# Sorted token ids by one transfer a tile, low parts waited for later, and a smaller first piece of rows

## The chip, the cores and the metric

One core of one Trainium2 chip runs the whole program. The metric is the device time of one execution in microseconds. TensorE (PE) multiplies; VectorE (DVE), ScalarE (ACT) and GpSimd (POOL) do the elementwise work; SyncE (SP) issues most of the DMAs, POOL the indirect ones. All DMAs of the core run on the same 16 DMA engines.

## The reference

Three stages follow one another on 3072 tokens of 384 numbers.

```
y = linear_attention(r, k, v, w, u)            # 4 x 8 heads, 768 steps, 48 wide
x = y as (3072, 384)

logits = x @ w_gate;  e = argmax(logits)       # each token goes to one of 8 experts
scale  = softmax(logits)[e] * sigmoid(x @ w_output_gate)[e]
x[token] = scale * (relu(x @ w1[e]) @ w2[e])   # w1[e] 384 x 1024, w2[e] 1024 x 384

out = relu(x @ w_in) ** 2 @ w_out              # w_in 384 x 2048, w_out 2048 x 384
```

## The kernel before

Attention runs in pairs of heads and leaves its rows in DRAM (`x_rows`), with the gates' logits on the chip. Then comes `routing`: VectorE finds each token's expert and its place in that expert's list. Experts are worked in tiles of 448 tokens (SLOTS), each of four parts (SUB) of 128, 128, 128 and 64 rows. VectorE writes one-hot rows (`in_row`, `rows_of`, line 909) in four pieces of six token tiles each, and TensorE multiplies them by numbers: first only for the ids of tile 0 (line 1057), then for all tables (line 1065). Line 933 writes tile 0's `gather_ids`, POOL gathers its rows (line 770). `finish_tables` (line 971) writes the other ids and scales on VectorE, among them `scatter_ids`: for each row of each part, which token it is.

All products are made of float32r in three passes: high part by high part, low by high, high by low (PASSES). A high part is a rounded copy (ScalarE or POOL), a low part the difference (VectorE or POOL).

`experts_and_dense` has one tile function for each engine, run over the tiles of all experts by `tiles`. With these inputs every expert has one tile, so there are eight. `first=2` writes the first two experts out ahead of the loop; TensorE's own call has `first=0`. In one tile:
- TensorE does h = x W1 in eight blocks f (line 1363, passes outermost, then k), after a wait for all of W1, and y = h W2 in three blocks c (line 1382, passes innermost); before c = 0 and c = 1 it transposes the next tile's rows (line 1343).
- ScalarE copies the next expert's W1 high parts (line 1444), evicts h (line 1450) and between f = 3 and 7 scales the next tile's gathered rows part by part (line 1424), in order, so that a late part holds up the evictions behind it.
- VectorE makes low parts (lines 1521, 1527, 1501), copies the tile's four columns of `scatter_ids` to `scatter_now` (line 1533, after a wait for the id stores of the tile before), evicts y to `y_sb` (line 1538), and copies the gather ids and scales of the tile after next.
- POOL prepares W2 (lines 1281, 1283), then gathers the rows of the tile after next (line 770). In expert 0 it also prepares expert 0's W2 (line 1265).
- SP loads the weights of the expert after next (line 762), W2 after POOL's part, W1 after VectorE's; after the tile it stores `y_sb` to `y_columns` (line 1226) and the ids to `sorted_ids`, by two DMAs of single four-byte numbers, 384 and 64 (lines 1228 and 1231).

Tokens that pad a tile's end are overwritten by the next tile's, so stores of one kind must land in order.

The dense stage has six blocks of 512 tokens. TensorE waits for the low part of the block's y (for block 0 made by POOL, line 1296; for the others by VectorE), then makes h in 16 blocks f (line 1398, k outermost and passes innermost) and the output (line 1408). `out_ids` is loaded from `sorted_ids` once, and POOL scatters the output rows by it.

Of the kernel before, what the change touches and what calls it, by code (L numbers as in the profile page):

```python
# [7 lines left out]
I32 = mybir.dt.int32  # L8
# [3 lines left out]
P = 128  # L12
# [738 lines left out]
DENSE = 512  # L751
HALF_W = KX * F1
PIECES = (KX, KX)
PIECE = HALF_W // PIECES[0]

# [19 lines left out]
def routing(nc, ctx, block, sem, lgp, rows_ready, token_row, w1, w2, x_dram, x_stored, stage, W0, meta, meta_ready, needed_ready,  # L775
            gather_ids, scatter_ids, scales, scale_now, scale_ready, w_ready, stage_loaded, xg, x_loaded, raw, raw_loaded, rows_scaled):

# [45 lines left out]
    spread_ready, tabled = sem("spread_ready"), sem("tabled")  # L823
    ids_ready, hi_ready = sem("ids_ready"), sem("hi_ready")

    QUARTER = TILES // 4

    at = {}
# [17 lines left out]
    def _(dve):  # L846
# [60 lines left out]
        def rows_of(q):  # L907
            some, shape = slice(q * QUARTER, (q + 1) * QUARTER), [P, QUARTER, P]
            vec.tensor_tensor(in_row[:, some], over(row[:, some], shape), each(rows[:], shape), ALU.is_equal).then_inc(row_ready, 1)
# [10 lines left out]
        vec.tensor_tensor(first_numbers[:], in_part[:, :, the_first], over(token[:], [P, TILES, SUB]), ALU.mult).then_inc(first_ready, 1)  # L920
        for q in range(4):
            rows_of(q)
# [48 lines left out]
    def finish_tables(dve):  # L971

        vec = nc.vector

        def link(ins):
            n[0] += 1
            ins.then_inc(step, 1)
            dve.wait_ge(step, n[0])

        the_rest, by_kind = slice(SUB, PARTS), kT[:].rearrange("p (o k) -> p o k", o=1).to_broadcast(by_expert)  # L980
        link(vec.tensor_copy(found[:, the_rest], tab_ps[:, GATES + 2 * REST:GATES + 3 * REST]))
        vec.tensor_scalar(gather_ids[:, the_rest], found[:, the_rest], -1.0, 0.0, ALU.add, ALU.max)
        link(vec.tensor_scalar(empty[:], found[:], 0.0, NO_TOKEN + 1.0, ALU.is_equal, ALU.mult))
        vec.scalar_tensor_tensor(out=scatter_ids[:], in0=found[:], scalar=-1.0, in1=empty[:], op0=ALU.add, op1=ALU.add)
        link(vec.tensor_copy(scales[:, the_rest], tab_ps[:, GATES:GATES + REST]))
        link(vec.tensor_tensor(scales[:, the_rest], scales[:, the_rest], tab_ps[:, GATES + REST:GATES + 2 * REST], ALU.add))


        link(vec.tensor_scalar(left[:], tokens[:, 0:E], -1.0, float(DENSE), ALU.mult, ALU.add))
        link(vec.tensor_tensor(fits[:], over(left[:], by_expert), by_kind, ALU.is_gt))  # L990
        link(vec.tensor_tensor(fits[:], fits[:], used[:], ALU.mult))
        link(vec.tensor_reduce(needed[:], fits[:], AX.XY, ALU.add))
        vec.tensor_copy(meta[:, 3 * E:3 * E + 1], needed[0:1, :]).then_inc(needed_ready, 1)

    @block.sync
# [11 lines left out]
    def _(pool):  # L1007
# [3 lines left out]
        nc.gpsimd.memset(tokens[:, 0:1], 0.0)  # L1011
        nc.gpsimd.memset(gather_ids[:], 0)
        nc.gpsimd.memset(scales[:], 0.0)
        for t, pattern, base in ((rank[:], [[1, E]], -E), (kT[:], [[SLOTS, MAX_PER_EXPERT]], 0), (rows[:], [[1, P]], 0),
# [16 lines left out]
    def _(pe):  # L1031
# [22 lines left out]
        for t in range(TILES):  # L1054
            if t % QUARTER == 0:
                pe.wait_ge(row_ready, t // QUARTER + 1)
            ins = pe.matmul(first_ps[:, 0:SUB], in_row[:, t, :], first_numbers[:, t], start=(t == 0), stop=(t == TILES - 1))
# [35 lines left out]

    return finish_tables


def experts_and_dense(nc, ctx, block, sem, ident, w1, w2, w_in, w_out, x_dram, y_dram, id_dram, out, stage, W, meta, meta_ready,
                      needed_ready, gather_ids, scatter_ids, scales, scale_now, scale_ready, w_ready, stage_loaded, x_loaded,
                      h, xT, xg, y_sb, g, finish_tables, raw, raw_loaded, rows_scaled):

# [5 lines left out]

    gather_now, scatter_now = sb("gather_now", [P, SUB], I32), sb("scatter_now", [P, SUB], I32)
    yb = sb("yb", [P, KX, DENSE])
# [24 lines left out]
    y_stored, ids_stored = sem("y_stored"), sem("ids_stored")  # L1133
    gather_ready, scatter_ready = sem("gather_ready"), sem("scatter_ready")
    w_hi, w2_hi = sem("w_hi"), sem("w2_hi")
# [11 lines left out]
    R_AHEAD, G_AHEAD, O_AHEAD = BANKS, 2, 2  # L1147
    ID_STORES = 2 * 16
    W_OUT_PIECES = 12
# [51 lines left out]
    def _(sp):  # L1201
        sp.wait_ge(meta_ready, 1)
        sp.sem_inc(y_stored, S_AHEAD)
        sp.sem_inc(ids_stored, S_AHEAD)

# [13 lines left out]
        def tile(b, e, at, g):  # L1219
            at = nc.s_assert_within(at, 0, N_TOK, skip_runtime_bounds_check_because="no tile begins beyond the last token")  # L1220
            sp.wait_ge(scatter_ready, g + 1)
            sp.sem_inc(carrier, 1)

            sp.wait_ge(y_out, (g + 1) * KX)
            sp.sem_inc(carrier, 1)
            sp.dma_start(y_dram[:, bass.ds(at, SLOTS)].rearrange("(k p) t -> p k t", p=P), y_sb[:]).then_inc(y_stored, 16)
            whole = SUB - 1
            sp.dma_start(id_dram[bass.ds(at, whole * P), :].rearrange("(i p) o -> p i o", p=P),
                         scatter_now[:, 0:whole].rearrange("p (i o) -> p i o", o=1),
                         allow_slow_non_contiguous=True).then_inc(ids_stored, 16)  # L1230
            sp.dma_start(id_dram[bass.ds(at + whole * P, PART_ROWS[whole]), :], scatter_now[0:PART_ROWS[whole], whole:]).then_inc(ids_stored, 16)

        tiles(sp, tile, before=prepare, peeled=True, first=2)

        sp.wait_ge(ids_stored, S_AHEAD + tiles_of_all(sp) * ID_STORES)
        sp.sem_inc(carrier, 1)
# [88 lines left out]
    def _(pe):  # L1325
# [24 lines left out]
        def weights(b, e, t0):  # L1350
            pe.wait_ge(w_ready[0], (e + 1) * PIECES[0])
            pe.sem_inc(carrier, 1)

        def tile(b, e, at, g):
            pe.wait_ge(xt_hi, (g + 1) * HALVES)
            for f in range(NF1):
                pe.wait_ge(h_lo, g * NF1 + max(f - BANKS + 1, 0) + H_AHEAD)
                for q, (wp, xp) in enumerate(PASSES):
                    if f == 0 and q == 2:
                        pe.wait_ge(xt_lo, (g + 1) * HALVES)  # L1360
# [25 lines left out]
        pe.wait_ge(meta_ready, 1)  # L1386
        tiles(pe, tile, before=weights)

# [3 lines left out]
        def dense(m, last):  # L1392
            pe.wait_ge(yt_lo, m + 1)
            for f in range(NF2):
                pe.wait_ge(relu_ready, m * NF2 + f + 1)
                for k in range(KX):
                    for i, (wp, yp) in enumerate(PASSES):
                        ins = pe.matmul(h_ps[f % BANKS][:], w_in_of[wp][:, f // NF1, k, f % NF1 * P:(f % NF1 + 1) * P], yT[yp][:, k, :],  # L1398
# [94 lines left out]
    def _(dve):  # L1493
# [18 lines left out]
        next_gather(1)  # L1512
        next_scale(1)

        def prepare(b, e, t0):
# [8 lines left out]
        def tile(b, e, at, g):  # L1524
# [5 lines left out]

            dve.wait_ge(ids_stored, S_AHEAD + g * ID_STORES)
            dve.sem_inc(carrier, 1)
            nc.vector.tensor_copy(scatter_now[:], scatter_ids[:, bass.ds(g * SUB, SUB)]).then_inc(scatter_ready, 1)
            dve.wait_ge(y_stored, S_AHEAD + g * 16)
# [43 lines left out]

def program(nc, rkw, vs, gates, consts, w1, w2, w_in, w_out, x_dram, y_dram, id_dram, out):
    with ExitStack() as ctx:  # L1580
# [17 lines left out]
        meta_ready, needed_ready, raw_loaded = sem("meta_ready"), sem("needed_ready"), sem("raw_loaded")  # L1598
        rows_scaled = sem("rows_scaled")
        block = ctx.enter_context(nc.Block())  # L1600

        with ExitStack() as routed:
# [3 lines left out]
            gather_ids = other_end("gather_ids", [P, PARTS + AHEAD * SUB], I32)  # L1606
            scatter_ids = other_end("scatter_ids", [P, PARTS], I32)
            scales = other_end("scales", [P, PARTS + AHEAD * SUB])
            tables = (meta, meta_ready, needed_ready, gather_ids, scatter_ids, scales, scale_now, scale_ready, w_ready, stage_loaded)
            with nc.sbuf_tensor("lgp", [P, N_PAIRS * GROUPS, 2 * E], F32, side="right") as lgp:  # L1610
# [4 lines left out]
                with ExitStack() as aliased:  # L1615
# [9 lines left out]
                    with ExitStack() as phase:  # L1625
                        finish_tables = routing(nc, phase, block, sem, lgp, rows_ready, token_row, w1, w2, x_dram, x_stored, stage, W0, *tables, xg,
                                                x_loaded, raw, raw_loaded, rows_scaled)

                g = [sb(f"g{i}", [P, NF2, DENSE], F32R) for i in range(2)]
            W = (W0, sb("W1", [P, 2, 2 * HALF_W], F32R))  # L1630
            with ExitStack() as phase:
                experts_and_dense(nc, phase, block, sem, ident, w1, w2, w_in, w_out, x_dram, y_dram, id_dram, out, stage, W, *tables, x_loaded,
                                  h, xT, xg, y_sb, g, finish_tables, raw, raw_loaded, rows_scaled)

# [68 lines left out]
```

## Time and profile before

| | |
|---|---|
| time of 3 runs | median 898.89 us (897.95 to 901.04) |
| the profiled execution's own time | 902.04 us |
| span of its trace | 900.3 us, mean TensorE clock 0.989 |
| TensorE matmul busy | 857.4 us (95%) |
| VectorE, ScalarE, POOL busy | 481.7 us, 380.8 us, 159.2 us |
| by stages, in the trace | attention to about 216 us, routing to 243, experts to 497, dense to the end |
| DMA | 99.34 MB in 47263 packets, 13984 of them under 512 B |

The span runs from the first to the last instruction of one profiled execution; the 1.74 us between it and the execution's time lie around it. Busy times of different engines overlap. A clock of 1 is TensorE at 2.4 GHz, 0.5 at 1.2 GHz. A busy matmul row is pipelined work: its mean duration is longer than the pace at which such products follow one another.

### The profile page before, as it was taken

Reading aid. Unit: us, or ns where it says so; the run is one execution under the profiler, and the core shown is the slowest. Engines: PE = TensorE matmul, PEld = TensorE weight load, DVE = VectorE, ACT = ScalarE, POOL = GpSimd, SP = SyncE. Lnnn points to the kernel's source line nnn. Section 1 sums busy time; section 2 is a strip of 40 time slices with the busy share of each in tenths; the row PEclk is TensorE's granted clock in tenths of the full one; section 3 lists DMA queues with packets and bytes.
Section 4 is the critical chain, followed back from the end, with each engine's and each line's share of the span. In section 5 each row is a group of like instructions: output and inputs, shape, how many; then the busy total and the mean of one; then the engine's idle time right before and its main releaser. Section 6 shows DMA issues by size and latency. Waiting matters only on the chain.

```text
span 900.3 us, 26385 instructions
## 1 busy us (share of the span) xinstructions
PE 857.4 (95%) x10769; PEld 778.6 (86%) x10770; DVE 481.7 (54%) x888; ACT 380.8 (42%) x735; POOL 159.2 (18%) x114
## 2 busy tenths in 40 slices
PE   5789999998898999999999999999999999999997
PEld 4679888886797999999999789899899899899897
DVE  6679999999943334324342770550550640640630
ACT  4457777787432324324423650540530530530620
POOL 1000000000278254344525101001000001001001
PEclk9889999999999999999999999999999999999999
DMA  7247777773337556556557310010010010000000
GB/s 297 83 187 259 249 256 253 261 283 99 102 121 154 179 157 131 120 165 170 96 167 198 73 36 27 9 35 26 9 41 20 9 44 17 9 9 26 1 9 27
DMA packets 47263, 99.34 MB, mean 110 GB/s; under 512 B 13984, under 2 KB 34112, under 8 KB 43264
## 3 DMA queue, kind: packets, MB, share of 16 engines
q1 hardware_dynamic: 42320, 86.15, 30.8%
q0 software_dynamic: 3936, 11.60, 4.3%
q10 hardware_dynamic: 976, 1.18, 0.4%
q8 instruction: 18, 0.29, 0.2%
q14 instruction: 13, 0.11, 0.0%
HBM read 83.97 MB, written 14.96 MB: 110 GB/s over the span
## 4 chain that ended last, share of the span: by engine, by line
PE 70%; DVE 11%; issue 6%; DMA 6%; POOL 2%; SPq 1%; ACT 0%; POOLq 0%; DVEq 0%; ACTq 0%
PE y_banks L1408 22%; PE h_banks L1398 22%; PE y_banks L1382 11%; PE h_banks L1363 10%; DMA x_rows<-xs 3%; DVE A L652 2%; PE yt L321 2%; DVE St L662 2%; DVE K L638 1%; DMA xg<-x_rows,gather_now 1%; DVE T L584 1%; PE xt_ps L1343 1%; DVE RK L609 1%; DMA stage<-in_w 1%; POOL xg L770 1%
## 5 line engine op out<-in xcount | busy, mean ns | idle before, releaser
L1408 PE MATMUL y_banks<-W,g 128*128 128x384 f32 x1152 | 200.8, 334 | 0.0
L1408 PEld LDWEIGHTS y_banks<-W,g 128*128 128x128 f32 x1152 | 200.0, 188 | 0.5
L1398 PE MATMUL h_banks<-yT,W 128*128 128x512 f32 x864 | 198.9, 392 | 0.7 <-POOL yT L1296 0.7
L1398 PEld LDWEIGHTS h_banks<-yT,W 128*128 128x128 f32 x864 | 162.1, 188 | 36.1 <-issue 1.0
L1477 ACT ACTIVATE relu<-h_banks 128x512 f32<-128x512 f32 x96 | 57.4, 598 | 235.1 <-PE h_banks L1398 235.1
L1382 PE MATMUL y_banks<-h,W 128*128 128x448 f32 x576 | 123.1, 371 | 0.0
L1363 PE MATMUL h_banks<-xT,W 128*128 128x448 f32 x576 | 119.8, 367 | 1.5 <-DVE W L957 1.5
L1363 PEld LDWEIGHTS h_banks<-xT,W 128*128 128x128 f32 x576 | 108.0, 188 | 12.0 <-issue 1.9
L1382 PEld LDWEIGHTS y_banks<-h,W 128*128 128x128 f32 x576 | 107.9, 190 | 9.8
L1556 DVE TENSOR_TENSOR relu<-relu 128x512 f32<-128x512 f32 x96 | 66.6, 694 | 68.1 <-ACT g L1481 67.7
L1574 DVE COPY stage<-y_banks 128x384 f32<-128x384 f32 x24 | 13.4, 558 | 164.9 <-PE y_banks L1408 164.9
L1313 POOL DMA_INDIRECT out<-stage,ids_now x24 | 23.4, 977 | 344.2 <-DVE stage L1574 336.5
L1563 DVE TENSOR_TENSOR g<-relu,g 128x512 fp32r<-128x512 f32 x96 | 66.4, 692 | 3.5 <-DVE relu L1556 0.3
L1527 DVE SCALAR_TENSOR_TENSOR h<-h_banks,h 128x448 fp32r<-128x448 f32 x64 | 38.3, 621 | 52.3 <-ACT h L1450 52.3
L1481 ACT ACTIVATE g<-relu 128x512 fp32r<-128x512 f32 x96 | 60.7, 632 | 3.4
L1538 DVE COPY y_sb<-y_banks 128x448 f32<-128x448 f32 x24 | 15.0, 625 | 84.9 <-PE y_banks L1382 84.9
L652 DVE TENSOR_TENSOR A<-sc,masks 128x768 f32<-128x768 f32 (+1 forms) x71 | 53.7, 757 | 7.9 <-PE yt L321 4.0
L1283 POOL TENSOR_TENSOR W<-stage,W 128x3072 fp32r<-128x3072 f32 x8 | 54.5, 6808 | 1.2 <-POOL W L1281 1.1
L321 PE MATMUL yt<-A,V 64*48 64x64 f32 (+1 forms) x2688 | 52.1, 230 | 2.7 <-issue 2.7
L1450 ACT ACTIVATE h<-h_banks 128x448 fp32r<-128x448 f32 x64 | 34.7, 542 | 46.4 <-PE h_banks L1363 45.1
L321 PEld LDWEIGHTS yt<-A,V 64*48 64x48 f32 x2688 | 47.7, 124 | 4.9 <-issue 4.9
L770 POOL DMA_INDIRECT xg<-x_rows,gather_now x36 | 36.4, 1010 | 73.0 <-DVE gather_now L1504 64.7
(173 smaller groups left out, 956.0 us busy)
## 6 DMA issues: line engine op xcount, KB each, us to landing
stage<-in_w SPq DMA_DIRECT2D x15, 1536.0 KB, 7.7
V<-in_vs SPq DMA_DIRECT2D x16, 1296.0 KB, 8.2
RK<-in_rkw SPq DMA_DIRECT2D x15, 1160.0 KB, 5.2
y_columns<-y_sb SPq DMA_DIRECT2D x8, 672.0 KB, 3.6
x_rows<-xs SPq DMA_DIRECT2D x32, 144.0 KB, 7.1
yb<-y_columns SPq DMA_DIRECT2D x5, 768.0 KB
stage<-in_w_in SPq DMA_DIRECT2D x2, 1536.0 KB, 8.6
stage<-in_w_out SPq DMA_DIRECT2D x2, 1536.0 KB, 7.7
```

The source lines that it names most:

```text
L321: ins = pe.matmul(y, V[p.s][half(g), at:at + D], a, start=(l == 0 and c == 0), stop=False, skip_group_check=True)
L652: ins = nc.vector.tensor_tensor(unit(p.s, l, cols), src, m, ALU.mult)
L770: nc.gpsimd.indirect_dma_start(out=xg[rows, i, :], out_offset=None, in_=x_dram, in_offset=bass.IndirectOffsetOnAxis(ap=ids[rows, i:i + 1], ...
L1283: nc.gpsimd.tensor_tensor(new[:, 1], staged, new[:, 0].bitcast(F32), ALU.subtract).then_inc(w_ready[1], PIECES[1])
L1363: ins = pe.matmul(h_ps[f % BANKS][:, 0:SLOTS], w1_of(b, wp)[:, k, f * P:(f + 1) * P], xT[xp][:, k, :], start=(k == 0 and q == 0), stop=(k ...
L1382: ins = pe.matmul(y_ps[c % 2][:, 0:SLOTS], w2_of(b, wp)[:, f, c * P:(c + 1) * P], h[hp][:, f, :], start=(f == 0 and q == 0), stop=(f == NF ...
L1398: ins = pe.matmul(h_ps[f % BANKS][:], w_in_of[wp][:, f // NF1, k, f % NF1 * P:(f % NF1 + 1) * P], yT[yp][:, k, :], start=(k == 0 and i == ...
L1408: ins = pe.matmul(y_ps[s % 2][:, 0:X], g[gp][:, f, s * P:(s + 1) * P], w_out_of[wp][:, f, :], start=(f == 0 and i == 0), stop=(f == NF2 - ...
L1477: nc.scalar.activation(r[f % 2][:], h_ps[f % BANKS][:], ACT.Relu).then_inc(relu_ready, 1)
L1481: nc.scalar.activation(g[0][:, f, :], r[f % 2][:], ACT.Square).then_inc(g_hi, 1)
L1556: nc.vector.tensor_tensor(r[f % 2][:], r[f % 2][:], r[f % 2][:], ALU.mult).then_inc(squared, 1)
L1563: nc.vector.tensor_tensor(g[1][:, f, :], r[f % 2][:], g[0][:, f, :].bitcast(F32), ALU.subtract).then_inc(g_lo, 1)
```

## The change

- `scatter_ids` becomes 64 columns wide (PARTS is 56, the rest is zeroed), and is transposed once in 32 x 32 blocks on VectorE, in two instructions (`turn_ids`), right after the tables are finished and the next gather's ids and scales are copied. SP writes the transposed ids by four DMAs to a table in DRAM, `ids_by_part`, 128 ids for each part. After each tile one DMA copies 448 ids from the table to `sorted_ids`, DRAM to DRAM, after a wait for the id transfer of the tile before. `scatter_now`, its copy and its semaphore are gone.
- TensorE begins expert 0 when W1's high part is there, and waits for the low part before the second pass of its first block. Its first two experts are written out ahead of the loop, as on the other engines.
- A dense block begins when the high part of y is there; the low part is waited for before the third pass of the first block f. The passes are outermost, k innermost.
- The one-hot rows come in five pieces, of 2, 4, 6, 6 and 6 token tiles.

```diff
@@ -750,6 +750,8 @@
 HALF_W = KX * F1
+
+TURNED = 32
 PIECES = (KX, KX)
...
@@ -821,9 +823,11 @@
     spread_ready, tabled = sem("spread_ready"), sem("tabled")
-    ids_ready, hi_ready = sem("ids_ready"), sem("hi_ready")
+    ids_ready = sem("ids_ready")
     QUARTER = TILES // 4
+
+    ROWS = (0, 2, QUARTER, 2 * QUARTER, 3 * QUARTER, TILES)
...
@@ -905,7 +909,7 @@
         def rows_of(q):
-            some, shape = slice(q * QUARTER, (q + 1) * QUARTER), [P, QUARTER, P]
+            some, shape = slice(ROWS[q], ROWS[q + 1]), [P, ROWS[q + 1] - ROWS[q], P]
             vec.tensor_tensor(in_row[:, some], over(row[:, some], shape), each(rows[:], shape), ALU.is_equal).then_inc(row_ready, 1)
...
@@ -918,7 +922,7 @@
         vec.tensor_tensor(first_numbers[:], in_part[:, :, the_first], over(token[:], [P, TILES, SUB]), ALU.mult).then_inc(first_ready, 1)
-        for q in range(4):
+        for q in range(len(ROWS) - 1):
             rows_of(q)
...
@@ -981,7 +985,7 @@
         link(vec.tensor_scalar(empty[:], found[:], 0.0, NO_TOKEN + 1.0, ALU.is_equal, ALU.mult))
-        vec.scalar_tensor_tensor(out=scatter_ids[:], in0=found[:], scalar=-1.0, in1=empty[:], op0=ALU.add, op1=ALU.add)
+        link(vec.scalar_tensor_tensor(out=scatter_ids[:, 0:PARTS], in0=found[:], scalar=-1.0, in1=empty[:], op0=ALU.add, op1=ALU.add))
         link(vec.tensor_copy(scales[:, the_rest], tab_ps[:, GATES:GATES + REST]))
...
@@ -991,6 +995,12 @@
         vec.tensor_copy(meta[:, 3 * E:3 * E + 1], needed[0:1, :]).then_inc(needed_ready, 1)
+
+    def turn_ids(dve):
+
+        for i in range(2):
+            some = slice(i * TURNED, (i + 1) * TURNED)
+            nc.vector.transpose(turned_ids[:, some], scatter_ids[:, some]).then_inc(ids_turned, 1)
...
@@ -1010,6 +1020,7 @@
         nc.gpsimd.memset(gather_ids[:], 0)
+        nc.gpsimd.memset(scatter_ids[:, PARTS:], 0)
         nc.gpsimd.memset(scales[:], 0.0)
...
@@ -1052,8 +1063,8 @@
         for t in range(TILES):
-            if t % QUARTER == 0:
-                pe.wait_ge(row_ready, t // QUARTER + 1)
+            if t in ROWS:
+                pe.wait_ge(row_ready, ROWS.index(t) + 1)
             ins = pe.matmul(first_ps[:, 0:SUB], in_row[:, t, :], first_numbers[:, t], start=(t == 0), stop=(t == TILES - 1))
...
@@ -1131,7 +1142,7 @@
     y_stored, ids_stored = sem("y_stored"), sem("ids_stored")
-    gather_ready, scatter_ready = sem("gather_ready"), sem("scatter_ready")
+    gather_ready = sem("gather_ready")
     w_hi, w2_hi = sem("w_hi"), sem("w2_hi")
...
@@ -1145,7 +1156,8 @@
     R_AHEAD, G_AHEAD, O_AHEAD = BANKS, 2, 2
-    ID_STORES = 2 * 16
+
+    ID_AHEAD = P // TURNED * 16
     W_OUT_PIECES = 12
...
@@ -1201,7 +1213,6 @@
         sp.sem_inc(y_stored, S_AHEAD)
-        sp.sem_inc(ids_stored, S_AHEAD)
...
@@ -1218,21 +1229,24 @@
             at = nc.s_assert_within(at, 0, N_TOK, skip_runtime_bounds_check_because="no tile begins beyond the last token")
-            sp.wait_ge(scatter_ready, g + 1)
-            sp.sem_inc(carrier, 1)
...
             sp.dma_start(y_dram[:, bass.ds(at, SLOTS)].rearrange("(k p) t -> p k t", p=P), y_sb[:]).then_inc(y_stored, 16)
-            whole = SUB - 1
-            sp.dma_start(id_dram[bass.ds(at, whole * P), :].rearrange("(i p) o -> p i o", p=P),
-                         scatter_now[:, 0:whole].rearrange("p (i o) -> p i o", o=1),
-                         allow_slow_non_contiguous=True).then_inc(ids_stored, 16)
-            sp.dma_start(id_dram[bass.ds(at + whole * P, PART_ROWS[whole]), :], scatter_now[0:PART_ROWS[whole], whole:]).then_inc(ids_stored, 16)
+
+            sp.wait_ge(ids_stored, ID_AHEAD + g * 16)
+            sp.sem_inc(carrier, 1)
+            sp.dma_start(id_dram[bass.ds(at, SLOTS), :].rearrange("(x t) o -> x (t o)", x=1),
+                         id_table[bass.ds(g * SUB * P, SLOTS), :].rearrange("(x t) o -> x (t o)", x=1)).then_inc(ids_stored, 16)
+
+        sp.wait_ge(ids_turned, 2)
+        table = id_table.rearrange("(i c q t) o -> q c i (t o)", i=2, q=P // TURNED, t=TURNED)
+        for q in range(P // TURNED):
+            sp.dma_start(table[q], turned_ids[q * TURNED:(q + 1) * TURNED, :].rearrange("c (i t) -> c i t", i=2)).then_inc(ids_stored, 16)
...
-        sp.wait_ge(ids_stored, S_AHEAD + tiles_of_all(sp) * ID_STORES)
+        sp.wait_ge(ids_stored, ID_AHEAD + tiles_of_all(sp) * 16)
         sp.sem_inc(carrier, 1)
...
@@ -1348,7 +1362,10 @@
         def weights(b, e, t0):
-            pe.wait_ge(w_ready[0], (e + 1) * PIECES[0])
+            if isinstance(e, int) and e == 0:
+                pe.wait_ge(hi_ready, KX)
+            else:
+                pe.wait_ge(w_ready[0], (e + 1) * PIECES[0])
             pe.sem_inc(carrier, 1)
...
@@ -1356,6 +1373,9 @@
                 for q, (wp, xp) in enumerate(PASSES):
+                    if isinstance(e, int) and e == 0 and f == 0 and q == 1:
+                        pe.wait_ge(w_ready[0], PIECES[0])
+                        pe.sem_inc(carrier, 1)
                     if f == 0 and q == 2:
...
@@ -1384,17 +1404,20 @@
         pe.wait_ge(meta_ready, 1)
-        tiles(pe, tile, before=weights)
+        tiles(pe, tile, before=weights, first=2)
...
         def dense(m, last):
-            pe.wait_ge(yt_lo, m + 1)
+            pe.wait_ge(yt_hi, m + 1)
             for f in range(NF2):
                 pe.wait_ge(relu_ready, m * NF2 + f + 1)
-                for k in range(KX):
-                    for i, (wp, yp) in enumerate(PASSES):
+                for i, (wp, yp) in enumerate(PASSES):
+                    if f == 0 and i == 2:
+                        pe.wait_ge(yt_lo, m + 1)
+                        pe.sem_inc(carrier, 1)
+                    for k in range(KX):
                         ins = pe.matmul(h_ps[f % BANKS][:], w_in_of[wp][:, f // NF1, k, f % NF1 * P:(f % NF1 + 1) * P], yT[yp][:, k, :],
...
@@ -1511,6 +1534,7 @@
         next_scale(1)
+        turn_ids(dve)
...
@@ -1528,9 +1552,6 @@
-            dve.wait_ge(ids_stored, S_AHEAD + g * ID_STORES)
-            dve.sem_inc(carrier, 1)
-            nc.vector.tensor_copy(scatter_now[:], scatter_ids[:, bass.ds(g * SUB, SUB)]).then_inc(scatter_ready, 1)
             dve.wait_ge(y_stored, S_AHEAD + g * 16)
...
@@ -1604,9 +1625,10 @@
             gather_ids = other_end("gather_ids", [P, PARTS + AHEAD * SUB], I32)
-            scatter_ids = other_end("scatter_ids", [P, PARTS], I32)
+            scatter_ids = other_end("scatter_ids", [P, 2 * TURNED], I32)
+            turned_ids = other_end("turned_ids", [P, 2 * TURNED], I32)
             scales = other_end("scales", [P, PARTS + AHEAD * SUB])
-            tables = (meta, meta_ready, needed_ready, gather_ids, scatter_ids, scales, scale_now, scale_ready, w_ready, stage_loaded)
+            tables = (meta, meta_ready, needed_ready, gather_ids, scatter_ids, turned_ids, ids_turned, scales, scale_now, scale_ready, w_ready, stage_loaded)
             with nc.sbuf_tensor("lgp", [P, N_PAIRS * GROUPS, 2 * E], F32, side="right") as lgp:
...
@@ -1697,6 +1719,7 @@
     id_dram = nc.dram_tensor("sorted_ids", (N_TOK + SLOTS, 1), I32, kind="Internal").ap()
+    id_table = nc.dram_tensor("ids_by_part", (2 * TURNED * P, 1), I32, kind="Internal").ap()
     out = nc.dram_tensor("out", (N_TOK, X), F32, kind="ExternalOutput").ap()
-    program(nc, *ins, x_dram, y_dram, id_dram, out)
+    program(nc, *ins, x_dram, y_dram, id_dram, id_table, out)
     return _run(nc, [arrays], core_ids=[0]).results[0]["out"]
...
```

## Rows read from the trace of the kernel before

**Rows 1.** Chain that ended last, in order of time: start us, us, what

```profile
341.18 14.87 PE h_banks L1363 x72
...
356.71 4.86 PE y_banks L1382 x24
...
362.22 10.11 PE y_banks L1382 x48
...
862.20 33.32 PE y_banks L1408 x192
```

**Rows 2.** Waits of all engines: engine line waited for: us in total, times, longest us

```profile
PE xt_ps L1343 <- ACT xg L1424: 4.0, 2, 3.3
...
PE h_banks L1398 <- POOL yT L1296: 0.7, 1, 0.7
```

**Rows 3.** Stretches: length, busy us (instructions) of PE, PEld, DVE, ACT, POOL, clock, DMA share, GB/s

```profile
274.53:310.14 35.61, 32.29 (x158) 29.44 (x156) 12.58 (x19) 10.52 (x17) 21.18 (x11) 0.95 0.75 191
...
341.02:372.33 31.31, 31.31 (x158) 28.38 (x157) 12.03 (x19) 10.65 (x17) 13.38 (x6) 1.00 0.60 145
```

**Rows 4.** Timeline 262 to 312 us: start us, us, engine line operation [idle before, releaser]

```profile
277.01 1.82 POOL L770 DMA_INDIRECT xg<-x_rows,gather_now  x1
...
279.13 1.92 POOL L770 DMA_INDIRECT xg<-x_rows,gather_now  x1 [0.30 <-issue]
...
280.11 0.61 SPq L1231 DMA_DIRECT2D sorted_ids<-scatter_now  x1
...
282.68 12.81 SPq L762 DMA_DIRECT2D stage<-in_w  x2
...
285.01 0.62 ACT L1424 ACTIVATE xg<-xg,scale_now 128x384 f32<-128x384 f32 x1 [2.44 <-DMA xg<-x_rows,gather_now]
...
292.18 0.61 ACT L1424 ACTIVATE xg<-xg,scale_now 128x384 f32<-128x384 f32 x1 [6.12 <-DMA xg<-x_rows,gather_now]
...
292.94 0.87 PE L1343 MATMUL xt_ps<-fixed,xg 128*128 128x128 f32 x3 [3.32 <-ACT xg L1424]
```

**Rows 5.** DMA issues of 276 to 283 us: KB each, median us to landing

```profile
xg<-x_rows,gather_now POOLq DMA_INDIRECT x4, 12.2
...
sorted_ids<-scatter_now SPq DMA_DIRECT2D x1, 0.2 KB, 14.8
```

**Rows 6.** DMA issues of 310 to 314 us

```profile
y_columns<-y_sb SPq DMA_DIRECT2D x1, 672.0 KB, 3.4
...
sorted_ids<-scatter_now SPq DMA_DIRECT2D x1, 0.2 KB, 8.9
```

**Rows 7.** Stretches, columns as in rows 3

```profile
244.00:248.00 4.00, 4.00 (x21) 3.64 (x20) 2.51 (x14) 3.24 (x5) 0.49 (x1) 1.00 0.92 332
...
287.00:292.00 5.00, 2.62 (x15) 2.17 (x13) 0.00 (x0) 0.00 (x0) 4.85 (x2) 1.00 1.31 98
...
316.00:322.00 6.00, 6.00 (x31) 5.55 (x31) 2.65 (x6) 3.17 (x7) 5.85 (x2) 1.00 0.48 18
```

**Rows 8.** Timeline 212 to 262 us, routing's one-hot rows and first ids

```profile
226.85 3.56 DVE L909 TENSOR_TENSOR in_row<-c_row,rows 128x768 fp32r<-128x768 f32 x4
...
231.47 0.16 DVE L933 TENSOR_SCALAR gather_ids<-first_ps 128x4 int32<-128x4 f32 x1
```

**Rows 9.** Timelines that hold 243 to 258 us

```profile
243.47 15.12 PE L1363 MATMUL h_banks<-xT,W 128*128 128x448 f32 x72 [1.50 <-DVE W L957]
...
246.63 0.15 DVE L1507 COPY scale_now<-scales 128x4 f32<-128x4 f32 x1
...
250.35 1.15 DVE L1527 SCALAR_TENSOR_TENSOR h<-h_banks,h 128x448 fp32r<-128x448 f32 x2
...
251.02 7.19 PEld L1363 LDWEIGHTS h_banks<-xT,W 128*128 128x128 f32 x36 [0.24 <-issue]
```

**Rows 10.** Timeline of PE, 26 to 60 us

```profile
51.73 0.37 PE L263 MATMUL sc<-R,K 48*64 48x64 f32 x2 [3.51 <-issue]
```

**Rows 11.** Timeline 478 to 515 us

```profile
494.01 3.48 POOL L1296 TENSOR_TENSOR yT<-yb,yT 128x1536 fp32r<-128x1536 f32 x1
```

More of the change, by code:

```diff
@@ L775, in routing @@
 def routing(nc, ctx, block, sem, lgp, rows_ready, token_row, w1, w2, x_dram, x_stored, stage, W0, meta, meta_ready, needed_ready,
-            gather_ids, scatter_ids, scales, scale_now, scale_ready, w_ready, stage_loaded, xg, x_loaded, raw, raw_loaded, rows_scaled):
+            gather_ids, scatter_ids, turned_ids, ids_turned, scales, scale_now, scale_ready, w_ready, stage_loaded, xg, x_loaded, raw, raw_loaded, rows_scaled, hi_ready):
     def sb(name, shape, dt=F32):
@@ L1092, in _, with experts_and_dense @@
                 ins.then_inc(numbers_ready[0], 1)
[L1094 to L1099, printed above, removed]
+    return finish_tables, turn_ids
+def experts_and_dense(nc, ctx, block, sem, ident, w1, w2, w_in, w_out, x_dram, y_dram, id_dram, id_table, out, stage, W, meta, meta_ready,
+                      needed_ready, gather_ids, scatter_ids, turned_ids, ids_turned, scales, scale_now, scale_ready, w_ready, stage_loaded, x_loaded,
+                      h, xT, xg, y_sb, g, finish_tables, turn_ids, raw, raw_loaded, rows_scaled, hi_ready):
     def sb(name, shape, dt=F32):
         return ctx.enter_context(nc.sbuf_tensor(name, shape, dt))
-    gather_now, scatter_now = sb("gather_now", [P, SUB], I32), sb("scatter_now", [P, SUB], I32)
+    gather_now = sb("gather_now", [P, SUB], I32)
     yb = sb("yb", [P, KX, DENSE])
@@ L1576, in _, with program @@
         all_blocks(dve, dense, peeled=1)
-def program(nc, rkw, vs, gates, consts, w1, w2, w_in, w_out, x_dram, y_dram, id_dram, out):
+def program(nc, rkw, vs, gates, consts, w1, w2, w_in, w_out, x_dram, y_dram, id_dram, id_table, out):
     with ExitStack() as ctx:
@@ L1598, in program @@
         meta_ready, needed_ready, raw_loaded = sem("meta_ready"), sem("needed_ready"), sem("raw_loaded")
-        rows_scaled = sem("rows_scaled")
+        rows_scaled, ids_turned, hi_ready = sem("rows_scaled"), sem("ids_turned"), sem("hi_ready")
         block = ctx.enter_context(nc.Block())
@@ L1625, in program @@
                     with ExitStack() as phase:
-                        finish_tables = routing(nc, phase, block, sem, lgp, rows_ready, token_row, w1, w2, x_dram, x_stored, stage, W0, *tables, xg,
-                                                x_loaded, raw, raw_loaded, rows_scaled)
+                        finish_tables, turn_ids = routing(nc, phase, block, sem, lgp, rows_ready, token_row, w1, w2, x_dram, x_stored, stage, W0, *tables, xg,
+                                                x_loaded, raw, raw_loaded, rows_scaled, hi_ready)
                 g = [sb(f"g{i}", [P, NF2, DENSE], F32R) for i in range(2)]
@@ L1631, in program @@
             with ExitStack() as phase:
-                experts_and_dense(nc, phase, block, sem, ident, w1, w2, w_in, w_out, x_dram, y_dram, id_dram, out, stage, W, *tables, x_loaded,
-                                  h, xT, xg, y_sb, g, finish_tables, raw, raw_loaded, rows_scaled)
+                experts_and_dense(nc, phase, block, sem, ident, w1, w2, w_in, w_out, x_dram, y_dram, id_dram, id_table, out, stage, W, *tables, x_loaded,
+                                  h, xT, xg, y_sb, g, finish_tables, turn_ids, raw, raw_loaded, rows_scaled, hi_ready)
 def tokens_of(bits):
```

## The prediction

> **What bounds the kernel.** I read the chain that ended last first. From the third expert to the end it is TensorE alone: an expert tile is 14.87 us of first products, 4.86 and 10.11 us of second products and twelve short transposes, and the last dense block ends the program with 33.32 us of products [rows 1]. Nothing that another engine does there costs time unless TensorE waits for it. So the second view is the list of waits: from the hand-over to the experts onwards TensorE waits for transposed rows (3.3 us at once, behind ScalarE's scaling), and 0.7 us for POOL's low part of yT [rows 2]. The third view is a table of two tiles: expert 1's tile spans 35.61 us at a mean clock of 0.95, an undisturbed one 31.31 [rows 3]; by the chain (transposes of 0.66, 0.65 us are the other pieces) a steady tile is 31.15. Expert 1's tile thus holds 35.61 - 31.15 = 4.46 us that no other has: a wait of 3.32 us, and TensorE at the lower of its two clock levels just after it.
>
> What causes it is in the timeline [rows 4]. The rows for tile 2 are gathered by four indirect DMAs from 277.01 us on. The first is scaled by ScalarE at 285.01, the second only at 292.18, and at 292.94 TensorE gets what it wanted at 292.94 - 3.32 = 289.62. The gather was issued at 279.13 and landed 12.2 us after, the median of the tile's four; the second id store beside it took 14.8 [rows 5]. One tile on, with no gather near, the y store (672 KB) lands in 3.4 us, but the small id store, 64 numbers, in 8.9 [rows 6]. And the DMA engines: while a weight load runs alone they move 332 GB/s at a share of 0.92; in 287 to 292 they are fully busy and move 98, and in 316 to 322, again behind the id stores, 18 GB/s [rows 7]. So 448 four-byte writes per tile choke the DMA engines for 5 to 6 us, in every tile; only in expert 1's tile is something urgent in flight then, because its gather starts late (POOL had to finish a weight part first).
>
> **The change, part by part.**
>
> (a) *Ids by one transfer from a table.* It takes away 448 four-byte writes, one SP issue and one VectorE copy a tile. On VectorE the copy is hidden behind TensorE, so nothing. On the DMA engines the choke of 5 to 6 us goes. What then limits the second gather? A load of 1536 KB and the store of 672 KB are before or beside it. The load's 1.57 MB, the store's 0.69 and the gathers' own 0.69 at the 332 GB/s of [rows 7] are 2.95 / 0.332 = 8.9 us; from some 278.3, when the load's data begin, until 287.2. TensorE wants it, scaled in 0.61 us, at 289.62, so there are nearly 2 us to spare. I take the whole stall as gone: -4.46. Bounds: 0 if the gather is as late as now, -4.46 if all goes.
> The next load of w1 is issued at 282.68, behind the second id store that ends at 280.11 + 0.61; with one id transfer fewer it comes about 1.1 us sooner (0.61 and the issue gap), and presses on the gather's last packets. This is the chief risk, priced below.
> The rule of the Trainium skill, page "DMA: Bandwidth & Descriptors", section "Specifications", is that a write below 512 B is a read-modify-write. The rows agree for four bytes (18 GB/s); by the rule the y store's 1792 B runs are harmless, and the table's 128 B runs are not. The same page, section "Queues, rings and completion order", says a DMA's semaphore write lands only after all earlier writes of that DMA engine, of whatever queue; by it a gather's landing waits for the id writes too, which is the 12.2 us, and the whole 4.46 us would go with them.
> The table itself: four DMAs of 64 runs of 128 B, once. SP is past the w2 load of expert 1 (near 260) before it issues them, and next to nothing is on its queue until 277. SP waits for the transposed ids, ready near 247, long before. Cost 0; if 256 short writes choke as 448 do, 3.4 us, still inside the hole; without the hole up to that. The table's wait stands ahead of w2 of expert 2 alone, which goes out near 277, and the tile's wait for its previous id transfer has a tile's length of cover.
>
> (b) *VectorE's two transposes, one link.* They stand after the table's last copies (246.63) and before its work for expert 1's weights and tile 0's low parts of h. There VectorE is the bound: of its two low parts from 250.35, 1.15 us both, the first ends near 250.95, and TensorE goes on at 251.02 after 0.24 us of idleness [rows 9]. So what is added counts in full. No transpose is in the trace. From below: the pitch of the small copies, 0.07 us each, so 0.14 and nothing for the link; from above: four times the 0.15 us copy each, 1.2 us, and 0.15 for the link. I take 0.15 each and 0.1 for the link, near the small copies: +0.4.
>
> (c) *First piece of rows of two tiles.* TensorE starts the first table's products some 0.5 us earlier, but it then waits for later pieces: four pieces take 3.56 us from 226.85 [rows 8], a pitch of 0.87 each for 768 columns. The last piece ends the same time plus one more fixed cost, 0.87 - 768/960 = 0.07, and six products stand behind it either way. gather_ids is written at 231.47 [rows 8], 1.06 us after VectorE's last piece: six products and VectorE's own small steps both lie in that time, so little can be won by either. Cost +0.07, on VectorE's chain to 250.95; bounds -0.2 (a product and a wake-up) to +0.15 (a small copy's whole duration).
>
> (d) *TensorE begins expert 0 on the high parts.* It waits 1.50 us for the low part now [rows 9] and starts at 243.47. Three products of high parts can run before, 0.62 us, which is the most it can gain in its first step. But TensorE waits again at 251.02, so all of it is swallowed: 0, and what is late next is VectorE's low part of (b). Sum of (b), (c), (d): tile 0 ends 0.47 us later (bounds -0.1 to +1.5).
> Two experts are also written out ahead of TensorE's loop. Cost 0: bounds by the rival on code.
>
> (e) *Dense blocks: high part first, passes outermost.* TensorE now waits for POOL's low part, which runs 494.01 to 497.49 [rows 11]; the high part, from which it is made, is there before. The six products ahead of the low pass take 1.4 us, so the whole 0.67 us of wait goes [rows 2]. Later blocks' waits are hidden already. The order of passes: L1363 has passes outermost, 14.87 / 72 = 206.5 ns a product, L1382 innermost, (4.86 + 10.11) / 72 = 207.9 ns [rows 1]: equal within 1.4 ns, times 864 products +-1.2 us. I take 0.
>
> Sum: -4.46 + 0.47 - 0.67 = -4.66 us. Against the profiled execution, 902.04 us (span 900.3 and 1.74 around it), 897.4. But the median of the runs shown, 898.89, is 3.15 us below that execution, and its runs span 3.1 us. Either profiling costs that (then 898.89 - 4.66 = 894.2), or the stall, which hangs on which packets are caught in the choke, is that much shorter in the median run (4.46 - 3.15 = 1.31 left to gain; 898.89 - 1.31 - 0.20 = 897.4). Nothing shown tells these apart; I take the middle, 895.8.
>
> **Rivals.**
> *The gather stays late.* The w1 load, issued 1.1 us sooner and right behind the y store, takes the engines, and the second gather lands behind it. For it: in 287 to 292 the share of the engines is full, and a load is what stands in their queue. Against: they then move 98 GB/s where a load by itself moves 332 [rows 7], so it is not the load that fills them. The stall stays, whole or in part: 898.89 + 0.47 - 0.67 = 898.7, or 896.5 with half of it.
> *The y store chokes, not the ids; slower.* Then the choke begins 1.1 us earlier and catches also the first gather, scaled at 285.01 now. ScalarE then starts both scalings at 292.2, TensorE's wait grows by a scaling and an eviction (0.61 + 0.5): 898.7 + 1.1 = 899.8. It decides if the first gather lands after 289. Against: the y store lands in 3.4 us, before the ids [rows 6].
> *TensorE waits for its code.* In the first part of the program it stood still for 3.51 us without a releaser while a block of instructions was fetched [rows 10]. Three entries into new code (expert 0, expert 1, the loop) at that price are 10.5: 898.89 - 4.66 + 10.5 = 904.7; it loses from the second wait on. Against: a product of an expert is some 0.2 us long, so a block of code lasts far longer there, and the steady tiles leave no room for a gap [rows 3].
> *The change doesn't do what it says:* the DRAM-to-DRAM transfer is cut into four-byte pieces again and chokes as before: 898.7, as the first rival.
>
> **Chances.** Forecast 0.62; gather late 0.16; y store 0.08; code 0.06; cut into pieces 0.08. Within the forecast's own range, 893.5 to 897.6, the stall's unknown size decides. Range: from 894.2 less two thirds of the pass order's bound (0.8), 893.4, to 899.2, which takes in most of the late gathers and leaves the y store and the code out. A difference under 0.3% (2.7 us, so 896.2 to 901.6) can't be told from none. Faster: four fifths of the forecast (0.50) and a little of the half stall, 0.52; slower: the code and a little of the y store, 0.08; same 0.40.
>
> **What would show it.** (a) The second gather of tile 2 lands within 9 us, no wait of L1343 for ScalarE, clock 1.00 after expert 1's first products, expert 1's tile 31.2 us, and 250 GB/s or more right after each y store where 18 stood. (b) TensorE's pause near 251 grows to 0.5 us or more. (c) gather_ids written at 231.5. (d) TensorE's first product near 242.8. (e) no wait before the dense blocks. The prediction is wrong if the stall remains with the ids gone, if the runs without a profile never had it, or if TensorE shows pauses without a releaser in the experts.

## The result

The changed kernel takes 897.0 us in the median of 12 runs (894.57 to 902.09), the kernel before 900.88 (897.63 to 907.23, 12 runs): ratio 0.9958, 95% interval 0.9938 to 0.9979, so 0.4% faster: the difference of the medians is -3.9 us, and the interval reaches from -1.9 to -5.6. The forecast was 895.8 from 898.89, which is -3.1 us, and its sum was -4.66 us.

The profiled executions are 6.2 us apart in span (900.3 and 894.1). 2.4 us of that lie before routing, where the two kernels are the same; from 30 to 70 us of the trace the granted clock was 0.83 before and 0.91 after. Rows of the changed kernel, first the chain that ended last (start us, us, what), against [rows 1]:

```profile
273.05 14.60 PE h_banks L1383 x72
287.64 0.65 PE xt_ps L1357 x6
288.30 4.87 PE y_banks L1402 x24
...
334.45 14.60 PE h_banks L1383 x72
...
355.22 9.93 PE y_banks L1402 x48
...
554.82 33.60 PE h_banks L1421 x144
...
856.02 33.32 PE y_banks L1431 x192
```

Stretches of the changed kernel, columns as in [rows 3] and [rows 7]: expert 1's tile, then 6 us that begin 4.8 us after the issue of a y store, as the third of [rows 7] does:

```profile
272.88:303.58 30.70, 30.70 (x157) 28.23 (x156) 12.32 (x18) 10.42 (x17) 21.14 (x11) 1.00 0.66 222
...
309.50:315.50 6.00, 6.00 (x31) 5.57 (x30) 3.02 (x6) 3.17 (x7) 5.54 (x2) 1.00 0.73 259
```

TensorE never waits in that tile, and in the second stretch the DMA engines move 259 GB/s where they moved 18. The timeline, against [rows 4]:

```profile
275.17 1.82 POOL L772 DMA_INDIRECT xg<-x_rows,gather_now  x1
...
277.29 1.92 POOL L772 DMA_INDIRECT xg<-x_rows,gather_now  x1 [0.31 <-issue]
277.41 0.72 SPq L1239 DMA_DIRECT2D sorted_ids<-ids_by_part  x1
...
279.82 13.39 SPq L764 DMA_DIRECT2D stage<-in_w  x2
...
285.23 0.62 ACT L1447 ACTIVATE xg<-xg,scale_now 128x384 f32<-128x384 f32 x1 [1.29 <-DMA xg<-x_rows,gather_now]
...
287.48 0.81 PE L1357 MATMUL xt_ps<-fixed,xg 128*128 128x128 f32 x6
```

DMA issues of 275 to 282 us (median us to landing), against [rows 5], then of 303 to 308, against [rows 6]:

```profile
xg<-x_rows,gather_now POOLq DMA_INDIRECT x4, 7.0
```

```profile
y_columns<-y_sb SPq DMA_DIRECT2D x1, 672.0 KB, 3.7
sorted_ids<-ids_by_part SPq DMA_DIRECT2D x1, 1.8 KB, 3.0
```

The second gather is scaled 7.9 us after its issue, not 13.1 (both in expert 1's tile), and one tile on the id transfer lands in 3.0 us, where the small id store took 8.9. So the mechanism is there. But the chain also shows two things that the forecast did not have: a dense block's first products take 33.60 us and not 32.97, and an expert's 14.60 and not 14.87.

By stages, from the first product or operation of each (before, after, us):

```
from                                    to              before   after   difference
start                                   first sum       216.16   213.76  -2.40
first sum of the logits' halves         gather_ids       15.31    15.93  +0.62
gather_ids                              expert 0         12.00    11.59  -0.41
expert 0's tile                                          31.06    31.61  +0.55
expert 1's tile                                          35.61    30.70  -4.91
tiles 2 to 6                                            155.48   153.50  -1.98
tile 7 with the wait for the dense stage                 31.99    30.70  -1.29
dense, first products (6 blocks)                        197.92   201.59  +3.67
```

Without the first row these are -3.75 us, close to the -3.9 of the medians. But the trace of before is one with the slower pace in tiles 2 to 7, and the trace of the changed kernel is not; some 2.4 us of the difference are that pace, which the experiments below find in either kind of kernel.

### The profile page after: what moved, and what is told of

It is laid out like the page before. It is cut to its first block, busy times and chain, and to the rows that moved or that the text cites. A ratio compares the mean times of both kernels' runs of the same rounds, so it can differ in the third digit from the quotient of the medians.

```text
span 894.1 us, 26345 instructions
## 1 busy us (share of the span) xinstructions
PE 857.9 (96%) x10769; PEld 778.0 (87%) x10770; DVE 479.8 (54%) x883; ACT 380.8 (43%) x735; POOL 158.9 (18%) x115
## 4 chain that ended last, share of the span: by engine, by line
PE 76%; DVE 14%; issue 6%; DMA 1%; ACT 0%; SPq 0%; DVEq 0%; POOL 0%; ACTq 0%; POOLq 0%
PE h_banks L1421 23%; PE y_banks L1431 22%; PE y_banks L1402 13%; PE h_banks L1383 13%; DVE A L652 3%; DVE K L638 2%; DVE St L662 2%; DVE T L584 2%; DVE RK L609 1%; PE xt_ps L1357 1%; PE yt L321 1%; DMA x_rows<-xs 1%; DVE R L609 1%; PE ms L355 1%; PE sc L263 0%
## 5 line engine op out<-in xcount | busy, mean ns | idle before, releaser
L1421 PE MATMUL h_banks<-yT,W 128*128 128x512 f32 x864 | 202.6, 395 | 0.0
L1402 PE MATMUL y_banks<-h,W 128*128 128x448 f32 x576 | 120.9, 368 | 0.0
L1467 ACT CAST W<-stage 128x1024 fp32r<-128x1024 f32 x21 | 20.6, 1045 | 65.0 <-PE y_banks L1402 65.0
```

The costliest lines, as they stand in the source:

```text
L1402: ins = pe.matmul(y_ps[c % 2][:, 0:SLOTS], w2_of(b, wp)[:, f, c * P:(c + 1) * P], h[hp][:, f, :], start=(f == 0 and q == 0), stop=(f == NF ...
```

## The experiments

Each expectation stands as it was written before the run.

**The ids alone.** The kernel before with `turn_ids`, the table, the link and SP's one transfer a tile; rows in four pieces, TensorE's loop and the dense stage as before.

> The kernel before with the ids' part of the change alone (two block transposes, the table in DRAM, one DRAM-to-DRAM transfer a tile). Theory: the 448 four-byte writes a tile choked the DMA engines; without them the second gather of tile 2 lands within 9 us of its issue, expert 1's tile is near 31 us in the trace, no wait of the transposes for ScalarE, and the time is 3 to 4.5 us below that of before in a pair of profiled runs that both would have had the stall; tile 0 grows by 0.3 us or less. Rival (y store chokes): the second gather still lands after 12 us and expert 1's tile stays near 35.6.

Measured: 899.47 us against 901.73 for before, ratio 0.9981 (0.9956 to 1.0006). Expert 1's tile is 30.70 us, no wait in it. So the ids' part takes away the whole stall, with the y store still there. But the medians are 2.3 us apart and not 5, and the interval holds 1, so this difference by itself can't be told from none. The dense blocks' first products take 33.60 us, although their code is the old one.

**The dense part alone.**

```diff
-            pe.wait_ge(yt_lo, m + 1)
+            pe.wait_ge(yt_hi, m + 1)
...
-                for k in range(KX):
-                    for i, (wp, yp) in enumerate(PASSES):
+                for i, (wp, yp) in enumerate(PASSES):
+                    if f == 0 and i == 2:
+                        pe.wait_ge(yt_lo, m + 1)
+                        pe.sem_inc(carrier, 1)
+                    for k in range(KX):
```

> The kernel before with the dense part alone (begin on the high part; passes outermost, k innermost). Theory: the wait of 0.67 us before the dense stage goes, but the order costs TensorE 233.3 - 229.0 = 4.3 ns a product, 0.62 us a block, 3.7 us in all: 3.0 us slower than before (+0.35%). Rival (the pace in the changed kernel came from where its code or buffers lie, not from the order): blocks of 32.97 us as before, time 0.7 us lower.

Measured: 901.21 us, ratio 0.9986 (0.996 to 1.0011). Its chain, with the first blocks of the dense stage behind expert 7's products:

```profile
494.94 2.07 PE y_banks L1382 x10
497.01 32.97 PE h_banks L1401 x144
529.98 33.29 PE y_banks L1411 x192
563.27 32.97 PE h_banks L1401 x144
```

No wait, and blocks of 32.97: my theory after the first look, that the order of the passes costs 4.3 ns a product, is wrong. The order is free, as the forecast had it, and the wait is gone. That the time is lower by it can't be seen in the medians.

**The five pieces of rows alone.**

```diff
+    ROWS = (0, 2, QUARTER, 2 * QUARTER, 3 * QUARTER, TILES)
...
-            if t % QUARTER == 0:
-                pe.wait_ge(row_ready, t // QUARTER + 1)
+            if t in ROWS:
+                pe.wait_ge(row_ready, ROWS.index(t) + 1)
```

> The kernel before with the five pieces of rows (2, 4, 6, 6, 6) alone. Theory: no gain; from VectorE's first sum of the logits' halves to gather_ids 15.3 us before; here 15.3 to 16.0, and TensorE's clock falls to the lower level during the small products and stays there for about 6.8 us instead of 3.4. Rival: TensorE was the bound, gather_ids comes 0.3 us or more earlier. Time: same within 1 us by either.

Measured: 901.74 us, ratio 0.9999 (0.9975 to 1.0024). Its timeline:

```profile
226.61 3.63 DVE L910 TENSOR_TENSOR in_row<-c_row,rows 128x256 fp32r<-128x256 f32 x5
...
232.21 0.16 DVE L934 TENSOR_SCALAR gather_ids<-first_ps 128x4 int32<-128x4 f32 x1 [0.94 <-PE first_ps L1058]
```

gather_ids comes 16.3 us after the first sum, and VectorE now waits 0.94 us for TensorE, whose clock was at the lower level from 229.5 us on for 6.8 us. VectorE's five pieces take 3.63 us, 0.07 more than the four of [rows 8]. Over all traces gather_ids comes after 15.3 us in six of the eight with four pieces (15.85 and 16.27 in the others), and after 15.37, 15.40, 15.43, 15.93, 16.30 and 16.35 in the six with five. So where the clock stays up the piece costs about 0.1 us; whether it makes the lower clock likelier early on isn't settled by these few.

**Two experts written out, nothing else.** `tiles(pe, tile, before=weights, first=2)`.

> The kernel before with TensorE's first two experts written out ahead of its loop, no other edit. Theory: where code lies or how often the loop came round decides the pace in the experts: the first products of tiles 3 to 7 take 14.6 us instead of 14.88 and blocks c = 1, 2 take 9.83 instead of 10.02, 2.6 to 3 us less in all. Rival (the ids' part did it): those tiles keep 14.88 and 10.02. Second rival: the pace differs from one execution to the next whatever the kernel.

Measured: 901.94 us, ratio 0.9992 (0.9961 to 1.0023). Tiles 3 to 6 are 31.15 us: writing the experts out did not bring the faster pace in this trace, and further down the kernel before shows it without that. Nor does TensorE stand still at the new entries.

**The place of yT.** The lost buffer `scatter_now` had stood ahead of `yb`; the allocator gives it 32 bytes, and all behind it moved down by 32. The changed kernel with another small buffer in its place:

```diff
+    ids_now = sb("ids_now", [P, DENSE // P], I32)
     yb = sb("yb", [P, KX, DENSE])
...
-    out_ids, ids_now = sb("out_ids", [P, N_TOK // P], I32), sb("ids_now", [P, DENSE // P], I32)
+    out_ids = sb("out_ids", [P, N_TOK // P], I32)
```

> The changed kernel with one 32-byte buffer declared ahead of yb, so that yT0 and yT1 begin where they did before the change (byte 211840 and 217984 of each partition, multiples of 64); the change had moved them to 211808 and 217952. Theory: the start of the moving operand sets the pace, so dense blocks of first products take 32.97 us and not 33.60, 3.8 us less than the changed kernel in all, some 893 us. Rival (the lost link, the pass order or where code lies sets it): they stay at 33.60.

Measured: 893.31 us (891.61 to 893.73) against 901.45, ratio 0.99 (0.9867 to 0.9933). This is the lowest median of all versions. Its chain:

```profile
489.56 32.97 PE h_banks L1422 x144
522.53 33.29 PE y_banks L1432 x192
```

And the kernel before with `sb("pad", [P, 8])` ahead of `yb`, nothing else:

> The kernel before with 32 unused bytes ahead of yb, so that yT0 and yT1 begin at 211872 and 218016, 32 bytes past a multiple of 64. No other edit. Theory: dense blocks of first products take 33.60 us and not 32.97, 3.8 us slower (+0.4%), second products unchanged at 33.30. Rival: unchanged blocks, unchanged time.

Measured: 904.79 us against 901.45, ratio 1.0035 (1.0009 to 1.0061). Its chain:

```profile
566.79 33.60 PE h_banks L1399 x144
600.39 33.28 PE y_banks L1409 x192
```

Thirty-two unused bytes make the old kernel slower by what the change gave away. Both directions agree: the place of yT, the moving operand (the one that streams through while the weights stand still), sets the pace. The 32 bytes also moved yb, the relu buffers and the ids behind yT, but these products read none of them, and their weights W0 had not moved.

**Aligned, with the rows in four pieces.**

> The same, and the one-hot rows in four pieces as before. Theory: gather_ids comes 15.3 us after the first sum of the logits' halves and not 15.9 to 16.3, tile 0 and all behind it move up by 0.6 to 1.0 us against the aligned kernel; some 892 us. Rival: the piece of two is free and the two kernels agree in this.

Measured: 894.35 us (891.28 to 896.4), ratio 0.991 (0.9874 to 0.9946): the gain that I expected isn't there, and six runs of each don't tell the two kernels apart. In its trace gather_ids comes after 16.27 us, with four pieces, and VectorE waits 0.99 us for TensorE, whose clock was low from 231.0 on for 6.8 us. In the first trace of the aligned kernel, with five pieces, it comes after 15.40 us, since the clock was up while TensorE made these products and fell only at 231.3.

**How small a multiple.**

> The changed kernel with the 96-byte buffer out_ids declared ahead of yb, so that yT0 begins at 211904 and yT1 at 218048: multiples of 64 but not of 128. If multiples of 64 are enough, dense blocks of first products take 32.97 us; if 128 is wanted, 33.60.

Measured: 899.74 us in one run. Its chain:

```profile
481.89 10.11 PE y_banks L1403 x48
...
558.76 33.60 PE h_banks L1422 x144
```

A multiple of 64 was not enough in this trace. Its experts, too, ran at their slower pace, nearly from the start. In other traces the two paces don't go together (four with the slower pace in the experts have dense blocks of 32.97, and three with the faster have 33.60), but 64 bytes rest on this one trace.

**Second and third profiles of the same kernels.**

> The kernel before, unchanged, for a second profile. If the two paces in the experts (14.60 or 14.88 us of first products a tile) belong to the kernel, tiles 3 to 7 take 31.15 us again; if they belong to the execution, they may take 30.70. Expert 1's tile: 35 us or more if the stall is in every execution; the wait before it need not be the same.

> The kernel before, unchanged, for a third profile: expert 1's tile 35 to 39 us. Tiles 3 to 7 at 31.15 or at 30.70: seen 4 and 2 times in six traces with four-byte id stores.

> The changed kernel, unchanged, for a second profile: expert 1's tile 30.7 us again, no wait for the second gather; dense blocks 33.60. Tiles 3 to 7 at 30.70 if the slower pace of the experts comes only where four-byte id stores choke the DMA engines; at 31.15 in some traces if it is a matter of the execution alone.

> The aligned kernel, unchanged, for a second profile, with the expectation of the changed kernel's second profile but dense blocks of 32.97 us.

Measured: 899.7, 905.86, 894.99 and 891.93 us. Expert 1's tile took 37.59, 34.54, 30.70 and 30.70 us; the dense blocks behind the first 32.97, 32.97, 33.60 and 32.97. In the second profile of before the second gather again held TensorE:

```profile
291.41 0.87 PE L1343 MATMUL xt_ps<-fixed,xg 128*128 128x128 f32 x3 [4.17 <-ACT xg L1424]
291.93 7.39 PE L1382 MATMUL y_banks<-h,W 128*128 128x448 f32 x24
```

The 24 products behind the wait took 7.39 us and not 5.12, because the clock was low from 290.0 for 6.8 us. In the third profile it was the third gather that came late: ScalarE waited 7.24 us for it with h's evictions behind, and TensorE lost 1.63 us to the low part of h and then ran at the lower clock for 3.4 us.

```profile
294.02 0.61 ACT L1424 ACTIVATE xg<-xg,scale_now 128x384 f32<-128x384 f32 x1 [7.24 <-DMA xg<-x_rows,gather_now]
...
295.78 2.18 PE L1382 MATMUL y_banks<-h,W 128*128 128x448 f32 x6 [1.63 <-DVE h L1527]
```

Tiles 3 to 6 took 31.15 us in the third profile, as in the first, but 30.70 in the second.

## Why the prediction was right, and where it wasn't

The direction and the main mechanism, the stall, were right. That the total came out so near was in part luck: the terms as the traces show them are -5.8 for the stall, +0.75 for tile 0, -0.67 for the wait and +3.67 for the dense blocks, -2.05 us in all, where the sum had -4.66. The interval of the measured difference, -1.9 to -5.6, holds both. The rest may be the pace in the experts, which was not forecast and was the slower one in more of the traces with four-byte stores; that is not shown.

*(a) The stall* was forecast at 4.46 us, read from one trace. In the seven traces with four-byte id stores expert 1's tile takes 34.54 to 38.58 us, 36.5 in the mean, and in the seven with the table 30.70 (six) and 31.15. So it is worth 5.8 us on the mean, and the term was too small by 1.3. The doubt that the runs without a profile hardly had the stall, which moved my forecast up by 1.6 us, was unfounded: their later median, 900.9 to 901.7, is near the profiled 902.04; the first three runs were merely low. The two rivals on the gather fell: counted from the start of expert 1's tile, the next w1 load was issued after 6.94 us and not 8.15, 1.2 us sooner (expected 1.1), and harmed nothing; and the y store, unchanged, lands in 3.7 us and leaves no choke. The transfer from DRAM to DRAM is 16 packets of 112 bytes a tile, not 448 of four, so the last rival fell too. The Trainium skill's page "DMA: Bandwidth & Descriptors", section "Specifications", says that for transfers below 512 B the DMA engines do read-modify-write. Whether they did so here no run shows; the table's 256 runs of 128 B landed 5.9 us after their issue (median) and cost no engine a wait, in the hole where they were put.

The trace of before shows one thing more: the choke comes behind the short writes, not while they are made. DMA packets of 286 to 288, 288 to 290, 290 to 292 and 292 to 294 us:

```profile
DMA packets 577, 0.56 MB, mean 279 GB/s; under 512 B 413, under 2 KB 460, under 8 KB 577
DMA packets 69, 0.10 MB, mean 52 GB/s; under 512 B 42, under 2 KB 45, under 8 KB 69
DMA packets 74, 0.21 MB, mean 105 GB/s; under 512 B 22, under 2 KB 24, under 8 KB 74
DMA packets 75, 0.28 MB, mean 142 GB/s; under 512 B 4, under 2 KB 7, under 8 KB 75
```

By 288 most of the four-byte packets are through, and for the six us after that the larger packets behind them hardly move; in the changed kernel each 2 us from 280 to 288 have 323 to 416 GB/s. Which property of the id stores does it (448 writes, four bytes each, two DMAs) was not varied by itself.

*(b), (c), (d) Tile 0.* Expert 1 begins 59.12 us after the first sum, 58.37 before: +0.75 against +0.47 forecast, within the bounds. The link cost 0.12 us, as assumed. The two transposes took 0.28 us together, but the premise that what is added there counts in full was wrong: VectorE stood idle for 1.29 us right behind the place where they were put, and now stands 1.09. From its copy of the scales to its first low part of W it is 1.44 or 1.45 us in the seven traces without transposes and 1.45 in the seven with them, so they cost nothing, and (b) was 0.13 us and not 0.4:

```profile
245.05 0.28 DVE L1003 STREAM_TRANSPOSE turned_ids<-scatter_ids 128x32 int32<-128x32 int32 x2
246.43 2.36 DVE L1545 TENSOR_TENSOR W<-raw,W 128x1024 fp32r<-128x1024 f32 x2 [1.09 <-issue]
```

The same place in before, then TensorE in the changed kernel:

```profile
248.07 2.36 DVE L1521 TENSOR_TENSOR W<-raw,W 128x1024 fp32r<-128x1024 f32 x2 [1.29 <-issue]
...
241.28 7.86 PE L1383 MATMUL h_banks<-xT,W 128*128 128x448 f32 x36 [1.08 <-ACT xT L1451]
...
242.79 5.97 PEld L1383 LDWEIGHTS h_banks<-xT,W 128*128 128x128 f32 x30 [0.42 <-issue]
...
249.38 7.56 PE L1383 MATMUL h_banks<-xT,W 128*128 128x448 f32 x36 [0.24 <-issue]
```

The rest is (c): 0.62 where 0.07 was forecast. TensorE's clock was low from 228.2 on, for 6.8 us, and VectorE waited 0.57 us for the ids' products; in the second trace of the changed kernel, with the clock up, (c) is 0.12. As for (d), TensorE started expert 0 11.59 us after gather_ids and not 12.00, 0.41 sooner, and that was lost, as the forecast had it, but sooner than it said: its weight loads paused for 0.42 us at 242.79, after the first six products, until VectorE's low part of xT was done (242.68). The pause near 251, at 249.38 here, is 0.24 us as before; the forecast's sign, a growth to 0.5 us or more, did not come.

*(e) Dense.* The wait went. The order costs nothing: 32.97 us a block by either. But the step "cost an edit at nothing" failed for the edit that nobody would cost: taking away a 16-byte buffer moved yT by 32 bytes, and each of the 864 products of the six blocks then took 233.3 ns and not 229.0. That is +3.67 us, two thirds of what the ids had won, and no part of the sum held it.

*The pace in the experts* was not forecast either. Tiles 3 to 6 took 31.15 us in five of the seven traces with four-byte stores, always from the second block of products of tile 2 on, and in one of the seven with the table. The same kernel showed both. It is worth 0.45 us a tile. That the choke brings it on is possible, but five of seven against one of seven doesn't show it, and the cause stays open.

## What to carry to other kernels

- Count the writes of a store, not its bytes: behind 448 numbers stored one by one the DMA engines moved little for 5 to 6 us, and the price was paid by whichever transfer happened to be urgent then. Transposing them on the chip once, and moving runs, made it vanish.
- After an edit that adds or drops a buffer, compare the addresses of all matmul operands behind it, and the microseconds per block of products in stages that were not touched. A small buffer belongs behind the large ones, or in the gap of one that went.
- Read a stall's size from several executions before putting it into a sum.
- Before an added instruction is priced in full, look for idle time of its engine right behind the place where it goes.

## What the runs showed of the hardware

- The place of the moving operand (128 x 512, float32r) in a partition changes TensorE's pace. With yT0 and yT1 at multiples of 128 bytes: 229.0 ns a product, in nine of nine traces. At 32, 64 or 96 bytes past one: 233.3 ns, in five of five (one, one and three traces; the one at 64 stands alone).
- TensorE's 448-column products run at one of two paces, 202.7 or 206.7 ns, for whole stages, with the same kernel and the same addresses; xT stands 64 bytes past a multiple of 128 in all of these kernels. What chooses is open.
- In all seven traces of kernels with four-byte stores, TensorE's wait of 1.6 to 5.2 us within expert 1's tile was followed by 3.4 or 6.8 us at the lower clock level (1.2 GHz), so the stall cost more than its own length: 37.59 us for a tile that waited 4.17, against 30.70 without a wait.
